# Raw weight loads, gates and the first tile table moved in a Fourier transform stage; expert layers in tiles of 512 rows

## What was changed

In the transform stage six raw buffers instead of four take the weight pieces, and the load of a later piece is issued ahead of the stores of the present one; the gate columns of a batch are stored earlier. Squares, norms and gates of a batch are computed ahead of the mirrored copies of its rows, and the records of a batch are scattered quarter by quarter. The first part of the first table uses the rows of six batches instead of seven, for eight tiles instead of fifteen. The expert layers use 59 tiles: 44 of 512 rows, 8 of 256 and 7 of 128. A bank of PSUM holds 512 rows of one hidden chunk instead of 256 rows of two; transposes come in two halves; the down products use two banks in turn for four blocks of 128 rows; records and results have three buffers instead of four. The second layer's weights are split two pieces per wide tile.

```diff
-EARLY = 15
-SETTLED = 8
+SIZES = (4,) * 14 + (4, 4, 2) * 2 + (4, 4, 1, 4, 4, 2) * 6 + (4, 4, 1)
+EARLY = 8
+SETTLED = 7
+RAWS = 6
+EARLY_BATCHES = 6
...
-    TILE = 2 * P
+    TILE = 4 * P
...
+                        sp.wait_ge(w2_crossed, b * 4 + (q - 3))
+                    if n + RAWS < 8 * B:
+                        load_raw(n + RAWS)
+                    for dst, src in ((w_high[0], high[buf][:].bitcast(f32)), (w_low[0], low[buf][:])):
...
+            for b in range(B):
                 for h in range(2):
+                    split_pieces(b, range(4 * h, 4 * h + 4))
+                    if b + 1 < B:
+
+                        sp.wait_ge(x_used[h], b + 1)
+                        load(h, x[b + 1, :, :])
+                    if b and h == 0:
+                        gate_columns(b - 1)
...
-                pool.wait_ge(mirrored, b * MB + MB)
                 pool.wait_ge(routing, b * RT + RT)
                 pool.sem_inc(stores_begun, 1)
                 for s in range(SLOTS):
+                    if s % QUARTER == 0:
+                        k = s // QUARTER
+                        pool.wait_ge(mirrored, b * MB + 3 * (k + 1) + (k == 3))
...
+            def body(b):
+                for pair in range(6):
+                    evacuate_pair(b, 0, pair)
+                    if b and pair == 0:
+                        for i in range(9, 12):
+                            square(b - 1, i)
+                        square_mid(b - 1)
+                        norms(b - 1)
+                    if b and pair == 1:
+                        mirror(b - 1, 0)
+                    if b and pair == 2:
+                        gate_exps(b - 1)
+                    if pair >= 3:
+                        high_part(8 * b + 1 + pair)
+                high_part(8 * b + 7)
...
         def up(pe, u):
 
-            w = halves(u) * P
...
+            w = size(u) * P
...
+            for f in range(FC):
+                if u or f >= 4:
+
+                    pe.wait_ge(hT_ready, FC * u + f - 3)
+                h = hbank[f % 4][:, 0:w]
+                for c in range(2):
+                    at = c * FF + f * P
+                    nc.tensor.matmul(h, up_high[:, u % 2, at:at + P], xT_high[:, c, 0:w], start=(c == 0),
                                      stop=False, skip_group_check=True)
+                for c in range(2):
+                    at = c * FF + f * P
                     nc.tensor.matmul(h, top_half(up_high[:, u % 2, at:at + P]), xT_low[:, c, 0:w], start=False,
                                      stop=False, skip_group_check=True)
                     done = nc.tensor.matmul(h, up_low[:, u % 2, at:at + P], xT_top[:, c, 0:w], start=False,
                                             stop=(c == 1), skip_group_check=True)
                 done.then_inc(h_ready, 1)
 
-        def down(pe, u):
+        def down(pe, u, between):
...
+            for s in range(size(u)):
+                g = subs(u) + s
+                if g >= 2:
+                    pe.wait_ge(y_scaled, g - 1)
+                y, rows = ybank[g % 2][:, 0:step_w], slice(s * P, (s + 1) * P)
```

More of the change, by code:

```diff
@@ L72, in transform_and_experts @@
     ROWS = DUMMY + TILE
-    FULLS = N // TILE
-    NG = FULLS // (GROUP - 1) + 1
-    NT = FULLS + TAIL
+    NT = len(SIZES)
+    QUADS, PAIRS, SINGLES = (SIZES.count(n) for n in (4, 2, 1))
     LAYER = E * WCOLS
     PARTS = LAYER // WCH // (8 * B)
-    PIECES = 11
-    SPLIT = 498
-    STRIDE = (LAYER - PIECES * SPLIT) // (NG - 2)
+    SPLIT = 512
+    SPARE = 1024
     GW = E + DIM
@@ L123, in seg_parts @@
         row_step, expert_step = slots[:, 3 * S + 1:3 * S + 2], slots[:, 3 * S + 2:3 * S + 3]
-        place, full_at, is_half = (slots[:, 4 * S + i * NT:4 * S + (i + 1) * NT] for i in range(3))
-        return below, per, ones, row_step, expert_step, place, full_at, is_half
+        consts = [slots[:, 4 * S + i * NT:4 * S + (i + 1) * NT] for i in range(5)]
+        return below, per, ones, row_step, expert_step, consts
     def table_range(phase):
         return (0, EARLY) if phase == 0 else (EARLY, NT)
-    BEGIN_STEPS, END_STEPS = (18, 20), (5, 5)
+    BEGIN_STEPS, END_STEPS = (18, 32), (5, 5)
     def begun(layer, phase):
@@ L153, in settle @@
             dve.wait_ge(tab, done[0])
-        cum, per_row, twice, least = (tcol[:, i:i + 1] for i in range(4))
-        t0, t1, t2, t3 = (tlen[:, i * E:(i + 1) * E] for i in range(4))
+        cum, per_row, quads, pairs, pair_start, rest, single_start, gap, spare = (tcol[:, i:i + 1] for i in range(9))
+        t0, t1, t2, t3, t4 = (tlen[:, i * E:(i + 1) * E] for i in range(5))
         if phase == 0:
@@ L294, in transform_and_experts @@
         squares = sb("squares", [P, 2, DIM], bf16)
-        raw = [sb(f"raw{i}", [P, WCH], f32) for i in range(DEPTH)]
+        splits_at = nc.sbuf_base
+        raw = [sb(f"raw{i}", [P, WCH], f32) for i in range(RAWS)]
         high = [sb(f"high{i}", [P, WCH], f32r) for i in range(DEPTH)]
         low = [sb(f"low{i}", [P, WCH], bf16) for i in range(DEPTH)]
-        sumsq = sb("sumsq", [P, SLOTS], f32)
+        splits_end = nc.sbuf_base
+        sumsq = sb("sumsq", [P, ROWTILES], f32)
+        sumsq_mid = sb("sumsq_mid", [1, 1], f32)
         norm = sb("norm", [P, SLOTS], f32)
@@ L349, in transform_and_experts @@
         init_g = sem("init_g")
-        raw_in = [sem(f"raw_in{i}") for i in range(DEPTH)]
+        raw_in = [sem(f"raw_in{i}") for i in range(RAWS)]
         high_done = sem("high_done")
@@ L392, in buffered, with raw_of @@
             return yrec[:, r, at, :]
-        def piece(b, q, i):
-            n = q * PARTS + i
-            return n, n % DEPTH
+        def raw_of(n):
+            return raw[n % RAWS], raw_in[n % RAWS], 16 * (n // RAWS + 1)
         def transform_sync(sp):
[L400 to L405, removed]
-                for q in places:
[L408 to L424, removed]
@@ L455, in transform_sync @@
             sp.dma_start(tri_f[:], tri_in).then_inc(rest_in, 16)
-            for n in range(DEPTH):
-                load_raw(0, n)
+            for n in range(RAWS):
+                load_raw(n)
             load(1, x[0, :, :])
@@ L515, in build_slots @@
             row_step, expert_step = slots[:, 3 * S + 1:3 * S + 2], slots[:, 3 * S + 2:3 * S + 3]
-            place, full_at, is_half = (slots[:, 4 * S + i * NT:4 * S + (i + 1) * NT] for i in range(3))
+            place, pair_here, single_here, quad_at, pair_at = seg_parts()[5]
             caps = float(CAP // P)
@@ L535, in build_slots @@
-            step(nc.gpsimd.tensor_tensor(row_step, row_step, slots[:, 3 * S + 5:3 * S + 6], ALU.add))
-            step(nc.gpsimd.tensor_tensor(expert_step, expert_step, ident[0:S, S - 1:S], ALU.subtract))
-            settle()
-            step(nc.gpsimd.tensor_tensor(per[:, 0:E], per[:, 0:E], ident[0:S, 2 * E - 1:S - 1], ALU.add))
-            settle()
-            step(nc.gpsimd.tensor_tensor(per[:, 0:E], per[:, 0:E], ident[0:S, 2 * E:S], ALU.subtract))
-            for g in range(NG):
-                step(nc.gpsimd.memset(full_at[:, g * GROUP:min((g + 1) * GROUP, NT)], float(g)))
@@ L554, in build_slots @@
-            step(nc.gpsimd.memset(full_at[:, NT - 1:NT], -1.0))
-            settle()
-            for g in range(NG):
-                a, z = g * GROUP, min((g + 1) * GROUP, NT) - 1
-                step(nc.gpsimd.tensor_copy(place[:, a:z], full_at[:, a:z]))
+            step(nc.gpsimd.memset(row_step, caps))
+            step(nc.gpsimd.memset(expert_step, 1.0))
+            step(nc.gpsimd.memset(pair_here, 0.0))
+            step(nc.gpsimd.memset(single_here, 0.0))
+            step(nc.gpsimd.memset(quad_at, -1.0))
@@ new lines, in build_slots @@
+            step(nc.gpsimd.memset(pair_at, -4096.0))
+            seen = {4: 0, 2: 0, 1: 0}
+            for t, n in enumerate(SIZES):
+                step(nc.gpsimd.memset(place[:, t:t + 1], float(n * seen[n])))
+                seen[n] += 1
+            settle()
+            seen = {4: 0, 2: 0, 1: 0}
+            for t, n in enumerate(SIZES):
+                if n == 4:
+                    step(nc.gpsimd.memset(quad_at[:, t:t + 1], float(n * seen[n])))
+                if n == 2:
+                    step(nc.gpsimd.memset(pair_at[:, t:t + 1], float(n * seen[n])))
+                    step(nc.gpsimd.memset(pair_here[:, t:t + 1], 1.0))
+                if n == 1:
+                    step(nc.gpsimd.memset(single_here[:, t:t + 1], 1.0))
+                seen[n] += 1
@@ new lines, in build_slots @@
+            for k in range(3):
+                if k < 2:
+                    z = (k + 1) * E
+                    step(nc.gpsimd.tensor_scalar(slots[:, 3 * S + 3 + 2 * k:3 * S + 4 + 2 * k], ident[0:S, z - 1:z], -E * caps, None, ALU.mult))
+                    step(nc.gpsimd.tensor_scalar(slots[:, 3 * S + 4 + 2 * k:3 * S + 5 + 2 * k], ident[0:S, z - 1:z], -float(E), None, ALU.mult))
```

(204 more changed lines are left out.)

543 lines of the change are left out of this document (245 added, 298 removed).

## The program it belongs to

```python
X = np.fft.fft(np.fft.fft(x, axis=1), axis=2).real     # x: (8, 3072, 256)
x = X.reshape(24576, 256)
# layer 1: xn, en are x and expert_emb divided by their row norms
logits = xn @ en.T / tau                # layer 2: logits = x @ w_gate
expert_idx = np.argmax(logits, axis=1)
p = softmax(logits)
gate_w = p[np.arange(N), expert_idx]
for e in range(8):                      # w1[e]: (256, 1024), w2[e]: (1024, 256)
    mask = expert_idx == e
    out[mask] = gate_w[mask, None] * (np.maximum(x[mask] @ w1[e], 0) @ w2[e])
```

## Where the time went without the edit

| what | value |
|---|---|
| median of three runs | 2770.29 us (2770.04 to 2770.32) |
| the profiled execution: its own time | 2776.64 us |
| the profiled execution: span | 2774.9 us, 62957 instructions |
| TensorE matmuls (PE) busy | 2661.3 us, 96% of the span |
| TensorE weight loads (PEld) busy | 2416.6 us, 87% |
| VectorE (DVE) busy | 1283.0 us, 46% |
| ScalarE (ACT) busy | 1161.7 us, 42% |
| PE busy from 400 to 450 us | 36.23 of 50 us |
| PE busy from 2000 to 2400 us | 400.00 of 400 us |
| ACT relu, `hT_high`, 128x512 | 583 ns each |
| DVE low part, `hT_low`, 128x512 | 671 and 673 ns each |

### Its profile

How to read it: one execution, slowest core, us unless ns; L and a number is a source line. 1 busy time by engine, 2 the same in 40 slices (tenths; PEclk the granted TensorE clock), 3 DMA queues, 4 the chain that set the end, 5 groups by cost and what they waited for, 6 DMA issues and landing times. The chain is left out here.

```text
span 2774.9 us, 62957 instructions
## 1 busy us (share of the span) xinstructions
PE 2661.3 (96%) x22942; PEld 2416.6 (87%) x22942; DVE 1283.0 (46%) x3886; ACT 1161.7 (42%) x2463; POOL 636.2 (23%) x645
## 2 busy tenths in 40 slices
PE   6788887999999999999999999999999999999998
PEld 5777777999999999999999899999999999999997
DVE  8888883544444444444444443233233333332332
ACT  3654654444444434344344333333333334333332
POOL 2456554311111111111111111111111111111111
PEclk9998999999999999999999999999999999999999
DMA  9678865567545363535534142662522514163320
GB/s 294 175 205 237 231 177 187 155 219 259 192 164 183 94 250 97 181 113 171 189 109 162 52 140 78 220 246 83 204 69 75 204 47 140 47 246 112 100 86 29
DMA packets 253656, 431.58 MB, mean 156 GB/s; under 512 B 41742, under 2 KB 193059, under 8 KB 238628
## 3 DMA queue, kind: packets, MB, share of 16 engines
q1 hardware_dynamic: 225028, 351.62, 40.0%
q0 software_dynamic: 28320, 75.94, 8.0%
HBM read 768.41 MB, written 133.29 MB: 325 GB/s over the span
## 5 line engine op out<-in xcount | busy, mean ns | idle before, releaser
L1275 DVE SCALAR_TENSOR_TENSOR hT_low<-vbank,hT_high 128x512 bf16<-128x512 f32 (+1 forms) x412 | 276.4, 671 | 1133.6 <-ACT hT_high L1391 1133.6
L1422 ACT ACTIVATE yr<-rbank,meta 128x264 f32<-128x264 f32 (+1 forms) x206 | 98.3, 477 | 766.5 <-PE midbank L1477 743.9
L1253 POOL DMA_INDIRECT records<-yr,idx x199 | 193.5, 972 | 947.6 <-DVE idx L1333 809.6
L1253 POOL DMA_INDIRECT out<-yr,idx x199 | 193.5, 972 | 931.1 <-ACT yr L1422 887.0
L1475 PE MATMUL rbank<-down_high,hT_low 128*128 128x264 bf16 (+1 forms) x1648 | 385.5, 279 | 0.0
L1275 DVE SCALAR_TENSOR_TENSOR hT_low<-rbank,hT_high 128x512 bf16<-128x512 f32 (+1 forms) x412 | 277.2, 673 | 234.2 <-ACT hT_high L1391 234.1
L1477 PE MATMUL rbank<-down_low,hT_high 128*128 128x264 bf16 (+1 forms) x1648 | 382.0, 272 | 0.0
L1454 PE MATMUL vbank<-xT_low,up_high 128*128 128x256 bf16 (+1 forms) x1648 | 376.7, 272 | 0.0
L1454 PE MATMUL rbank<-xT_low,up_high 128*128 128x256 bf16 (+1 forms) x1648 | 376.5, 272 | 0.0
L1456 PE MATMUL vbank<-xT_top,up_low 128*128 128x256 bf16 (+1 forms) x1648 | 371.7, 269 | 0.0
L1456 PE MATMUL rbank<-xT_top,up_low 128*128 128x256 bf16 (+1 forms) x1648 | 371.7, 269 | 0.0
(11 more groups left out here) (229 smaller groups left out, 4377.7 us busy)
## 6 DMA issues: line engine op xcount, KB each, us to landing
up_high<-w_high SPq DMA_DIRECT2D x206, 1024.0 KB
down_high<-w_high SPq DMA_DIRECT2D x103, 1056.0 KB
up_low<-w_low SPq DMA_DIRECT2D x206, 512.0 KB
down_high<-w_high SPq DMA_DIRECT2D x103, 1024.0 KB
down_low<-w_low SPq DMA_DIRECT2D x103, 528.0 KB
down_low<-w_low SPq DMA_DIRECT2D x103, 512.0 KB
xt<-records SPq DMA_DIRECT2D x192, 258.0 KB, 3.2
raw<-in_weights SPq DMA_DIRECT2D x66, 249.0 KB, 3.2
```

Of the source, the lines that this page charges most:

```text
L1253: pool.indirect_dma_start(target, bass.IndirectOffsetOnAxis(idx[:, u % 4, s:s + 1], 0), yr[:, u % 4, s, lead:lead + width], None, bounds_c ...
L1275: nc.vector.scalar_tensor_tensor(hT_low[:, u % 2, 2 * i:2 * i + 2, 0:w], hbank[i][:].rearrange("p (c t) -> p c t", c=2)[:, :, 0:w], 0.0, h ...
L1422: y = nc.scalar.activation(yr[:, u % 4, s, 0:step_w], ybank[s][:, 0:step_w], ACT.Copy, scale=meta[:, u % 4, s, 0:1])
```

## On the chip

The edit hardly moved the run time (+0.34%).

The changed kernel took 2777.82 us (median of nine runs, 2773.61 to 2782.57) against 2768.9 us (nine runs, 2764.58 to 2773.0): a ratio of 1.0034, 95% interval 1.0023 to 1.0045. The forecast was 2683 us; the time rose by 9 us instead of falling by 87.

The account below looks back on a forecast made before the run. The prediction took VectorE as the path in the transform, with DMA 87% busy, and TensorE's issue from about 450 us on. Gains of 53 + 5 + 22 + 7 = 87 us gave 2683 us, range 2650 to 2720.

Parts of the forecast that it names:

- the gain forecast for the expert layers: Expert layers: wide tiles were to save 53 us, half as many rank products in the first layer perhaps 5.
- a fixed floor of the float32 matmul: Expert up products: float32 costs about 0.12 us at 128 and 256 columns alike; 512 cover it, about 0.214 a matmul.
- the gain of half a microsecond a tile: Up products of the 88 wide tiles: 10.3 us against 10.9 for two old tiles, 0.6 us saved on each.
- a stall at the hand-over: Expert layers: TensorE stalls between tiles, 1.5 us on each of 118, eating everything, 2860 us; chance of slower 0.03.
- the waits of VectorE: Transform stage: earlier loads and gate stores cut VectorE's gate-weight waits (17.9 us) and others, 3 us a batch, 22 us.
- a start on six batches: Transform to experts: starting the experts on the records of six batches gives some 7 us.

## Afterwards

### Why the prediction was wrong

The prediction was 2683 us, 87 us faster; the kernel came out 9 us slower. The main cause: the expert layers in tiles of 512 rows, which were to give 58 us, cost 28 us. With the transform part of the change alone and the old tiles the kernel took 2749.0 us, with the whole change 2777.0 us, before 2766.4 us, all on one chip. So the transform stage brought 17 us, and the expert layers spent them and 11 more. Of the 86 us between the gain forecast for the expert layers and their loss, some 40 go to the float32 matmul and some 28 to the tiles of 128 rows.

**The step that failed first: a fixed floor of the float32 matmul.** The prediction saw 0.12 us for a float32 matmul at 128 and at 256 columns, took that for a floor independent of width, and concluded that at 512 columns it would cost as little as bf16, 0.214 us. From 128 to 256 columns its time indeed hardly grows, while that of bf16 doubles. But at 256 columns it is already near the rate of the columns, and at 512 it doubled: steps, end to end in the trace, of 117 to 126 ns at 256 and of 228 to 233 ns at 512, against 109 and 216 ns for bf16. The wide up product measured 10.7 us, not 10.3; it replaces 10.9 us. Even with a covered floor the forecast was high by its own figures: a bf16 step of 0.108 us at 256 columns is 0.217 at 512, which makes 10.4 us and a gain of 42 us instead of 53. Measured by the period of a tile, from the start of its up product to the start of the next one's, a wide tile gained 0.13 us in the second layer (22.59 us for two of 11.356) and 0.28 us in the first (23.08 for two of 11.68), where the matmuls that rank the rows of a tile by expert come in and are halved too: 5.5 + 12.5 = 18 us instead of 58. With the float32 product of the wide tiles done in bf16, which leaves out its lower bits, the kernel took 2743.5 us, 34 us less, and the period of the second layer fell to 22.21 us: that is the gain of half a microsecond a tile that the prediction had booked.

For the weight load of a matmul the Trainium skill, "TensorE: Matmul & The Clock Gate", section "LDWEIGHTS (loading the stationary operand)", gives P / 1.2 ns for P columns, an estimate of 107 ns for the 128 columns here; the table in "Weight-path perf modes — Fast Weight Load (FWL) and DoubleRow" leaves the fast load off for FP32. The float32 step of 112 to 115 ns in the tile of 128 rows is 5 to 8 ns above that. The trace records a float32 weight load as 189 ns and a bf16 one as 97 ns, each overlapping its neighbours; no run changed the weights alone, so that the load sets the step at 128 columns is not shown. The same page, "Wait — 56ns, not 53.3ns?", has 215.7 ns between matmuls of 512 columns at the full clock; the bf16 step of 216 ns agrees, the float32 step of 228 to 233 ns does not.

**What the sum left out: tiles of 128 rows.** The transposes of a wide tile fill a whole bank, so the change does them in two halves, the second behind the first block of the running down product. A tile of 128 rows has no second block. TensorE then waited 1.42 us for ScalarE and VectorE before the next up product, twelve times. Taken from the periods of six tiles, less four wide ones and one of 256 rows, a tile of 128 rows cost 8.9 us in the first layer for 6.7 before, and 8.4 us for 6.6 in the second: 15 + 13 = 28 us over both layers. With both halves done ahead of the one-block down product, the second in a bank that is free then, the kernel took 2753.7 us, 23 us less. The prediction named a stall at the hand-over, but as an unlikely one on all 118 tiles and from buffers and router; it came only where the work that hides the transposes is missing. (The 2860 us that it gave for its stall are 2683 + 177, with the transform's gain still in; with the transform unchanged its own terms make 2889.)

**Also left out: the first tiles.** In the changed kernel the first five periods, the first of them without a down product, take 120.0 us where steady ones would take 103; with the old tiles the first four take 49.0 us for 40.5. That is 8.5 us more, and another 4 us go at later interruptions (table, weight pieces). These come from the traces alone. The largest single wait of the changed kernel, 5.6 us, is read from the timeline of SyncE and the waits of ScalarE:

```profile
520.19 0.84 SPq L1300 DMA_DIRECT2D raw<-in_weights  x2
521.80 10.01 SPq L1236 DMA_DIRECT2D records<-pad  x4
533.41 0.59 SPq L1207 DMA_DIRECT2D xt<-records  x1
```

```profile
ACT high L1485 <- DMA raw<-in_weights: 8.3, 1, 8.3
```

ScalarE waits 8.3 us for a raw piece of the second layer's weights while the queue is busy with pads, and the evacuation of a down block stands behind that piece in its program. That the pads are what held the piece was not tried.

**The ledger.** From the first up product to the end, the changed kernel against old tiles behind the same transform stage, by the traces: wide tiles -18 us, tiles of 128 rows +28, first tiles +8.5, later interruptions +4, in sum +22.5. Measured: 2352.9 - 2329.4 = +23.5 us. The timed runs have +28, and a second trace of the changed kernel, in which TensorE waited 12.1 us instead of 9.2 for the evacuation of down blocks, has 2358.8 - 2329.4 = +29.4.

**Right in kind, too large: the transform stage.** The prediction counted 22 us for the waits of VectorE and 7 us for a start on six batches; the part alone gave 17 us of the 29. The waits that it counted did go: VectorE's six waits for the gate weights, 17.9 us, vanished, only that of the last batch stayed (9.3 us before, 9.8 after), and the wait of 10.8 us for the first records vanished too. By the traces the stretch from the first batch's gate weights to the last batch's fell from 357.3 to 337.0 us, 20 us, and the stretch from there to the first up product from 27.6 to 14.9 us, 13 us. The timed runs have some 10 us less than the two traces, so how the gain splits between the two terms is open. Some 5 us of it were lost again in the expert layers. With the old tiles behind the changed transform stage the experts waited 2.3 us for the table where the kernel before hardly did, and the tiles behind this wait and behind the later one of 2.5 us took 13.35 and 13.04 us instead of 11.69 and 11.60. TensorE was busy all through them, at a mean granted clock of 0.87 and 0.88 where the kernel before had 1.00: for part of each it ran at the lower level, 1.2 GHz, with bf16 steps of 0.21 us instead of 0.11. The prediction had no term for such a loss.

### What to carry to other kernels

Two widths with the same time do not prove a floor: one can be the floor and the other the rate, and a third width, or the rate of another data type, has to tell. When a pipeline hides a chain behind "the rest of the tile", check the smallest tile of the schedule, for it has no rest; price each size, not the average tile. When one change has two halves, time one alone before reading the total, since here a gain of 17 us and a loss of 28 us looked like almost no effect. Let a window of waits end with the stage: one that ended at 420 us hid the longest wait of its kind, at 423 us.

### What the runs showed of the hardware

At 512 columns and a granted clock of 1.00 (from 2000 to 2400 us; the 2.4 GHz level) a float32 matmul (rounded high parts) ends 228 ns after a float32 one before it, and a bf16 matmul 216 ns after a bf16 one; at a change from bf16 to float32 or back it is 232 to 233 ns. At 256 columns the steps are 117 and 109 ns, at 128 columns 112 and 56 ns. The ends are modelled by the profile, but the groups agree from start to start: six matmuls of 512 columns, two of them float32, take 1341 ns, and 1296 ns with all six in bf16. By these figures, as an estimate and with the changes between types included, a float32 matmul costs some 13 ns more than a bf16 one at 256 columns and some 22 ns at 512. So wider moving operands removed the floor that shows at 128 columns, and only about 2 ns a pair for bf16; the rest of what float32 costs stayed and grew. How much of it belongs to the columns and how much to the change of type no run separates.

TensorE's granted clock fell for part of a tile behind waits of 2.3 and 2.5 us (a mean of 0.87 and 0.88 over tiles of 13.35 and 13.04 us); behind one wait of 2.5 us in the kernel before, and from 2000 to 2400 us in the changed kernel with its waits of 1.42 us, it stayed at 1.00.
